# Rounding the right side and the residual on ACT instead of a second DVE pass, in the first attention rounds

### What is the reference?

```python
def _attn_ref(q, k, v, beta):                      # q, k, v: (4, 8, 768, 48)
    k_n = k / (np.linalg.norm(k, axis=-1, keepdims=True) + 1e-06)
    for t in range(S):
        kt, vt, bt = (k_n[:, :, t], v[:, :, t], beta[:, :, t, None])
        y[:, :, t] = np.einsum('bhd,bhde->bhe', q[:, :, t], state)
        v_old = np.einsum('bhde,bhd->bhe', state, kt)
        state = state + bt[:, :, :, None] * np.einsum('bhd,bhe->bhde', kt, vt - v_old)
    return y

def reference(...):
    x = attention output as (3072, 384)
    x = _moe_ref(x)      # gate -> Sinkhorn -> sum over 8 experts of P * relu(x @ w1) @ w2
    return _moe2_ref(x)  # h = x @ w_in; (h * sigmoid(1.702 h)) @ w_out
```

### What does the change do?

In rounds 0 to 4, DVE computes the right side and the residual once each, in fp32. ACT makes the high bf16 half from that fp32 tile in SBUF, and DVE waits for it before it computes the low half. Rounds 5 to 23 are as before: DVE computes both twice, once with a bf16 and once with an fp32 output.

```diff
+        act_rhs, act_res = sem("act_right_side_high"), sem("act_residual_high")
...
+                    def right_high(p, a):
+
+                        j = place(p, a)[3]
+                        if p < EARLY_FROM:
+                            act.wait_ge(dve_r, j + 1)
+                            wait(act, pe_z0, j - 1)
+                            act.copy(rhs_hl[:, a, 0, :, :], rhs[:, a, :, :]).then_inc(act_rhs, 1)
+
+                    def residual_high(p, a):
+
+                        j = place(p, a)[3]
+                        if p < EARLY_FROM:
+                            act.wait_ge(dve_res, j + 1)
+                            wait(act, pe_xr, j - 1)
+                            act.copy(res_hl[:, a, 0, :, :], res[:, a, :, :]).then_inc(act_res, 1)
...
                         levels(1, 0)
                         if late is not None:
                             attended(late, 1)
+                        chain(right_high, 0)
                         levels(1, 1)
                         if nrm is not None:
                             roots(nrm)
+                        chain(right_high, 1)
                         chain(solved, 0)
                         levels(2, 0)
...
                         levels(3, 0)
                         levels(3, 1)
                         chain(scaled, 1)
+                        chain(residual_high, 0)
                         early(3)
                         turn()
                         levels(4, 1)
                         levels(4, 0)
+                        chain(residual_high, 1)
                         turn_16()
...
                         if k == 0:
                             wait(dve, pe_z0, j - 1)
-                            dve.tensor_copy(rhs_hl[:, a, 0, :, :], vn[:, c, :, :])
+                            if p >= EARLY_FROM:
+                                dve.tensor_copy(rhs_hl[:, a, 0, :, :], vn[:, c, :, :])
                             dve.tensor_copy(rhs[:, a, :, :], vn[:, c, :, :]).then_inc(dve_r, 1)
                         else:
                             dve.wait_ge(pe_ks, updates(p - 1, a) + 1)
-                            dve.tensor_tensor(rhs_hl[:, a, 0, :, :], vn[:, c, :, :], b_keys(a), ALU.subtract)
+                            if p >= EARLY_FROM:
+                                dve.tensor_tensor(rhs_hl[:, a, 0, :, :], vn[:, c, :, :], b_keys(a), ALU.subtract)
                             dve.tensor_tensor(rhs[:, a, :, :], vn[:, c, :, :], b_keys(a), ALU.subtract
                                               ).then_inc(dve_r, 1)
                         dve.wait_ge(dve_r, j + 1)
+                        if p < EARLY_FROM:
+                            dve.wait_ge(act_rhs, j + 1)
                         dve.tensor_tensor(rhs_hl[:, a, 1, :, :], rhs[:, a, :, :], rhs_hl[:, a, 0, :, :], ALU.subtract
                                           ).then_inc(dve_rl, 1)
...
-                        dve.tensor_tensor(res_hl[:, a, 0, :, :], rhs[:, a, :, :], b_keys(a), ALU.subtract)
+                        if p >= EARLY_FROM:
+                            dve.tensor_tensor(res_hl[:, a, 0, :, :], rhs[:, a, :, :], b_keys(a), ALU.subtract)
                         dve.tensor_tensor(res[:, a, :, :], rhs[:, a, :, :], b_keys(a), ALU.subtract).then_inc(dve_res, 1)
                         dve.wait_ge(dve_res, j + 1)
+                        if p < EARLY_FROM:
+                            dve.wait_ge(act_res, j + 1)
                         dve.tensor_tensor(res_hl[:, a, 1, :, :], res[:, a, :, :], res_hl[:, a, 0, :, :], ALU.subtract
                                           ).then_inc(dve_resl, 1)
```

### Where does the old version spend its time?

How to read it: one execution, slowest core, us unless ns; L and a number is a source line. 1 busy time by engine, 2 the same in 40 slices (tenths; PEclk the granted TensorE clock), 3 DMA queues, 4 the chain that set the end, 5 groups by cost and what they waited for, 6 DMA issues and landing times.

```text
span 2303.1 us, 37982 instructions
## 1 busy us (share of the span) xinstructions
PE 2261.4 (98%) x15003; PEld 1392.3 (60%) x15003; DVE 1041.3 (45%) x2051; ACT 950.9 (41%) x1839; POOL 1254.9 (54%) x1193
## 2 busy tenths in 40 slices
PE   6899999999999999999999999999999999999999
PEld 4767777776555555555555555555555555555555
DVE  5977777774333343343334334433433432322332
ACT  4565556555333333233333333333333345434333
POOL 6777676762265565455555455555655575435432
PEclk9999999999999999999999999999999999999999
DMA  3134333332432221131132112222211310000001
GB/s 113 53 120 127 121 111 127 112 116 90 165 98 55 83 86 53 28 87 51 51 87 83 53 53 83 60 62 66 87 51 51 106 35 4 27 14 14 15 23 60
DMA packets 127936, 165.84 MB, mean 72 GB/s; under 512 B 6864, under 2 KB 72848, under 8 KB 127760
## 3 DMA queue, kind: packets, MB, share of 16 engines
q1 hardware_dynamic: 127760, 163.42, 23.1%
HBM read 126.07 MB, written 37.32 MB: 71 GB/s over the span
## 4 chain that ended last, share of the span: by engine, by line
PE 74%; POOL 0%; DVE 0%; DMA 0%; ACT 0%; issue 0%; SPq 0%; DVEq 0%
PE bank L1504 41%; PE bank L1477 30%; PE bank L233 2%; DMA w_raw<-in_moe_w 0%; PE bank L1416 0%; POOL w_lo L1341 0%; PE bank L1517 0%; PE bank L1405 0%; POOL w_hi L1335 0%; POOL h_lo L1366 0%; ACT L1581 0%; DVE route L1717 0%; ACT h_out L241 0%; DVE colsum L1712 0%; DVE route L1705 0%
## 5 line engine op out<-in xcount | busy, mean ns | idle before, releaser
L1366 POOL TENSOR_TENSOR h_lo<-h_out,h_hi 128x512 bf16<-128x512 f32 x480 | 605.1, 1276 | 785.2 <-ACT h_hi L1601 785.2
L1601 ACT CAST h_hi<-h_out 128x512 fp32r<-128x512 f32 x480 | 297.2, 619 | 864.0 <-DVE h_out L1665 814.5
L1504 PE MATMUL bank<-h_hi,w_hi 128*128 128x512 f32 x1440 | 373.4, 408 | 0.0
L1504 PE MATMUL bank<-h_lo,w_hi 128*128 128x512 bf16 x1440 | 369.9, 379 | 0.5 <-issue 0.5
L1504 PE MATMUL bank<-h,w_lo 128*128 128x512 bf16 x1440 | 369.5, 379 | 0.0
L1665 DVE SCALAR_TENSOR_TENSOR h_out<-bank,w_raw 128x512 f32<-128x512 f32 x260 | 179.7, 691 | 368.2 <-PE bank L1477 274.8
L1504 PEld LDWEIGHTS bank<-h_hi,w_hi 128*128 128x128 f32 x1440 | 270.8, 188 | 68.3
L1602 ACT CAST h<-h_out 128x512 bf16<-128x512 f32 x480 | 295.8, 616 | 0.0
L1687 DVE TENSOR_TENSOR x_sum<-x_sum,bank 128x512 f32<-128x512 f32 x216 | 148.3, 688 | 303.2 <-PE bank L1504 303.2
L1504 PEld LDWEIGHTS bank<-h,w_lo 128*128 128x128 bf16 x1440 | 140.9, 98 | 169.9
L1504 PEld LDWEIGHTS bank<-h_lo,w_hi 128*128 128x128 bf16 x1440 | 138.4, 98 | 171.3 <-issue 9.0
(11 more groups left out here) (154 smaller groups left out, 3219.7 us busy)
## 6 DMA issues: line engine op xcount, KB each, us to landing
w_raw<-in_moe_w SPq DMA_DIRECT2D x50, 768.0 KB, 5.1
h_early<-h_out SPq DMA_DIRECT2D x124, 256.0 KB, 2.3
h_raw<-h_early SPq DMA_DIRECT2D x31, 1024.0 KB, 5.4
w_raw<-route_dram SPq DMA_DIRECT2D x96, 256.0 KB, 4.8
kq_t<-in_kq_rows SPq DMA_DIRECT2D x48, 256.0 KB, 2.8
kv<-in_kv_cols SPq DMA_DIRECT2D x24, 384.0 KB, 3.6
w_raw<-in_moe_w_in SPq DMA_DIRECT2D x4, 768.0 KB, 4.4
w_raw<-in_moe_w_out SPq DMA_DIRECT2D x4, 768.0 KB, 4.5
```

The source lines that it names most:

```text
L1366: pool.tensor_tensor(h_lo[:, s % 2, f, :], gated[:, n % 2, :], h_hi[:, s % 2, f, :].bitcast(F32), ALU.subtract).then_inc(pool_lo, 1)
L1504: m = pe.matmul(bank[:, 4 + kc, :], w, g_in, start=(n, f) == (1, 0), stop=(n, f) == (0, FC - 1))
L1601: act.copy(h_hi[:, s % 2, f, :], gated[:, n % 2, :]).then_inc(act_h, 1)
```

### How long did it take before?

| | before |
|---|---|
| time, median of three runs | 2305.17 us (2304.49 to 2306.16) |
| profiled execution: its time, its span | 2305.2 us, 2303.1 us |
| PE busy | 2261.4 us, 98% of the span |
| DVE busy | 1041.3 us, 45% |
| ACT busy | 950.9 us, 41% |
| POOL busy | 1254.9 us, 54% |
| granted TensorE clock | 0.997 |

### What was predicted before the run?

Until early products start, DVE's in-order queue and the PE and ACT chain on it were taken as the bound; 1.7 us a round net, 8.5 us in five, taken as 8, gave 2313.2 us, range 2308.5 to 2317.5 us.

### Faster or slower?

Run time stayed within half a per cent, up by 0.42%.

| | before | after |
|---|---|---|
| time, median of six runs | 2305.85 us (2304.49 to 2306.57) | 2315.24 us (2313.50 to 2319.62) |
| ratio of after to before | | 1.0042, 95% interval 1.0032 to 1.0052 |
| profiled execution: its time, its span | 2305.2 us, 2303.1 us | 2319.6 us, 2317.8 us |

The kernel became slower by 9.4 us. One run of one experiment, the kernel in which nobody rounds, was in a slow state, with 2543.91 us at a mean granted clock of 0.86, and its ratio leaves that run out.

The account below looks back on a forecast made before the run.

Parts of the forecast that it names:

- the four operations taken from it: DVE's queue, rounds 0 to 4: each removed operation held it about 0.27 us, 1.1 us a round, 5.4 us in five.
- behind the copy of the late output: First right side: ACT busy until 95.68, rounds until about 95.95, so the low half starts 0.5 us later.
- behind the scaling of the first solution: First residual: rounding follows the scaling ending at 103.02, so the low half starts near 103.3, 0.8 us later.
- behind two casts of the doubling's level 4: Second residual: rounding follows casts ending at 105.29; low half 0.6 us later, about 0.3 us of it in DVE's idle time.
- the second right side: ACT comes free about when the fp32 result is there, so the low half starts 0.1 us later.
- The alternative that the prediction named: ACT reaches the four roundings early enough that DVE never waits; 5.4 us gained, 2299.8 us; faster given 3%.
- 1.7 us a round: Predicted loss over the four places with the removed operations counted in; 8.5 us in five rounds, taken as 8.
- the four places: Low halves of first and second right side, first and second residual: 0.5, 0.1, 0.8 and 0.6 us later.
- idle time of DVE: Second residual: about 0.3 us of the 0.6 us delay falls into idle time that DVE had anyway.
- what the five rounds lose moves the end by as much: Once early products start, PE is the bound with unchanged work, so the five rounds' gain or loss reaches the end.
- a stall might be caught up elsewhere: Allowance on the five-round sum: 8.5 us taken as 8 us.
- the round that it read its terms from: The round of the cited rows: 17.8 us long, DVE idle for under 1 us, other engines waiting for it.

Follow-up runs that it names:

- the kernel in which nobody rounds: Against the kernel before: high halves of rounds 0 to 4 not computed, left at zero, DVE computes each result once without new waits; 2302.27 us, ratio 0.9987.

### Why was the prediction right, and which terms were too small?

The prediction was that the kernel gets slower by about 8 us, to 2313.2 us, because DVE, which bounds the first five rounds, would wait longer for ACT than the four operations taken from it had lasted. The kernel got slower by 9.4 us, from 2305.85 to 2315.24 us.

**The cause.** DVE waits for ACT. With ACT's four casts a round added and DVE left as it was, so that nothing new waits, the kernel took 2305.32 us, the time of before: the work on ACT is free. With DVE's four operations left out and no wait, it took 2302.27 us: their removal is a gain. Work and removal together, with the wait between them, give 2315.24 us, 13 us more than the removal alone. This wait is the only thing that neither of the two kernels has. In the trace it stands in front of each operation of DVE that computes a low half, what the rounding left out: 0.88, 0.49, 1.42 and 0.87 us in one round, each ended by ACT's rounding.

**The place in ACT's queue.** The prediction was that the roundings stand behind other work on ACT: behind the copy of the late output, behind the scaling of the first solution, behind two casts of the doubling's level 4. With the first two of these moved behind the roundings, and nothing else changed, the kernel took 2312.14 us, 3.1 us less (2.6 us less when each is set against the kernel before timed beside it). The cost is not one price for each hand-over either: the right side alone on ACT cost 2.6 us, the residual alone, which stands behind more work, 6.4 us.

**The price of the hand-over itself.** Where ACT was free, at the second right side, the low half begins 0.82 us after the start of the fp32 result instead of 0.65 us after the start of the first of two passes. So even in the best place the relay is 0.17 us slower than DVE doing both; four of them in five rounds would be 3.4 us, an estimate from that one place. The alternative that the prediction named, ACT so early that DVE never waits and 5.4 us gained, had no room there: the cast takes 0.35 us and needs a signal each way, while the pass that it replaces held DVE for 0.27 us. The Trainium skill, in VectorE: DVE Perf Modes, section on the TRN2 errata, has 224 cycles plus one per element for ScalarE from SBUF to SBUF at 1.2 GHz; for 192 elements that is 416 cycles, an estimate of 0.35 us, and the trace agrees with 0.34 to 0.36 us. The Trainium skill, in Perfetto Trace Analysis, section Optimizing Scalar/DVE Operations, says that offloading to Scalar "may make sense" where DVE is saturated. Here DVE was near that, busy for 17.5 of the 18.7 us of round 3, and the measurement decides otherwise: the kernel became 9.4 us slower, because DVE's very next operation needs the result.

**Terms that were too small.** The prediction reckoned 1.7 us a round. With the clock at 1.00 a round grew by 2.28 us, from 17.81 to 20.09 us. By the starts of the low halves in these two rounds, the four places lost 0.55, 0.18, 0.90 and 0.57 us, against 0.5, 0.1, 0.8 and 0.6 us predicted. Of the last 0.3 us were to fall into idle time of DVE, and that idle time was only 0.19 us. So the delays themselves were sized well, with 0.3 us missing in all. The largest miss had no term at all and is POOL, whose operations DVE's low halves now meet at other times: in the two rounds the low halves took 0.66, 0.57, 0.82 and 0.36 us, where they took 0.43, 0.76, 0.36 and 0.36 us before, 0.50 us more together. So 2.20 us of later starts and 0.50 us of longer operations make 2.70 us, of which 0.42 us came back elsewhere in the round, 0.19 us of it as that idle time.

**From a round to the whole kernel.** The prediction was that what the five rounds lose moves the end by as much, since behind them TensorE is the bound. That held: 11.2 us of lag in the profiled executions when the early products began (0.3 us of it from before the changed rounds) were 11.5 us at the end of the attention, and in the kernel with idle products added to keep TensorE busy a lag of 10.1 us there was one of 10.4 us at the end. The sum was 8.5 us and was cut to 8 us, because a stall might be caught up elsewhere; nothing was caught up behind the five rounds.

The prediction also took the five rounds as alike, and they are not. Five times 2.28 us would be 11.4 us, more than the 9.4 us measured. In the traces the rounds grew by 1.53, 1.20, 2.90, 2.99 and 2.27 us, in an execution 4.4 us above its median. Round 1 grew by only 1.20 us because the kernel before ran it at a granted clock of 0.91, in 18.89 us instead of the 17.81 us of the next round at 1.00. Rounds 2 to 4 ran at 0.92 after the change; at 1.00, in the kernel with the added idle products, they grew by 2.27, 2.29 and 1.66 us, and with these the sum is about 9 us, an estimate. So a round that was dearer than reckoned and rounds that grew less than the rest pulled in opposite directions, and that 8 us came as near to 9.4 us as it did is in part luck. The prediction also gave 17.8 us to the round that it read its terms from; it took 18.72 us, which changes none of its terms.

**What the removal was worth.** The prediction put it at 5.4 us, 0.27 us for each of twenty operations. It was 3.4 us, with an interval of 0.7 to 5.1 us (ratio 0.9987, 0.9978 to 0.9997), and 0.66 instead of 1.07 us in a round, since the rest turned into idle time of DVE, 0.27 us of it into a longer wait for TensorE. So even the removal with no wait at all would not have brought the 5.4 us.

### What carries over to other kernels?

Moving one of two passes to another engine saves its time only if the engine that loses it has something else to do until the result is back. Where the next operation in order needs the result, compare the time from the first operation to the one that needs the result, with both passes on the one engine (0.65 us here) and with the relay: the other engine's queue up to that place, the cast and the two signals (0.82 us at best, 1.20 to 1.77 us behind other work). The idle share of the receiving engine, 59% on ACT over the whole kernel, says nothing of this; the operation that stands ahead of the new one in its queue does, and moving two of them was worth about 3 us.

### What did the runs show of the hardware?

**A low half on DVE that starts behind an operation of POOL ends just after it.** In the changed kernel the low half of the first residual took 0.82 us in round 1. These are POOL and DVE, from the timeline after:

```profile
69.20 0.67 POOL L1126 TENSOR_TENSOR xx<-a_r,mask 128x256 f16<-128x256 f16 x1
...
69.27 0.82 DVE L927 TENSOR_TENSOR res_hl<-res,res_hl 128x192 bf16<-128x192 f32 x1 [1.21 <-ACT res_hl L713]
```

and the same operation before, in round 2:

```profile
84.65 0.36 DVE L899 TENSOR_TENSOR res_hl<-res,res_hl 128x192 bf16<-128x192 f32 x1
84.68 0.92 POOL L1095 TENSOR_TENSOR a_r<-lp,mask 128x256 f16<-128x256 f32 x1
```

After, DVE starts 0.07 us behind POOL and ends at 70.09 us, 0.22 us after POOL's end at 69.87 us. Before, DVE starts 0.03 us ahead of POOL and takes 0.36 us, and it is POOL's operation that is long, 0.92 us where the same one takes 0.73 us after. At the first right side it is the same: POOL ended at 61.59 us, DVE, which had started at 61.15 us, at 61.81 us, again 0.22 us later. The Trainium skill, in SBUF — State Buffer, section Who interferes with whom, says that a DVE instruction with two SBUF inputs contends with a GpSimd instruction that reads SBUF, and that the order of issue decides who blocks; the low half reads two SBUF tiles, and these traces agree. So a delay on DVE can change the length of its operations as well as their place. No run took POOL's operation away to price this alone.

**The clock fell behind gaps of TensorE in some rounds, and behind like gaps in others it did not.** In round 3 after, in slices of 1 us, TensorE was busy for 0.07 us from 102 to 103 us and for 0.00 us from 105 to 106 us, and from 108 to 110 us its granted clock was 0.50, which is 1.2 GHz of 2.4; before, the clock stayed at 1.00 in rounds 2 to 4. In the slice from 108 us on, the product with the first solution runs at this clock, and DVE waited 0.36 us for it before the residual. With idle products in two gaps the clock stayed at 1.00. But with two roundings earlier on ACT, round 2 had slices of 0.08 us (from 79 us) and 0.00 us (from 82 us) as well and stayed at 1.00, and in round 3, where no slice from 98 to 104 us was under 0.31 us, the clock fell to 0.50. So these traces do not show which gap lowers it. The price differs too: in the executions compared here a round at the lower clock was 0.6 to 0.7 us longer, but with the residual alone on ACT it cost nothing: round 2, with 0.50 from 87 to 89 us, took 19.33 us, and round 1, with 1.00, took 19.32 us.
